# A third exponential buffer for the fourth quarter of three units of the ELU stage

### What is the reference?

```python
kv = np.einsum('bhsd,bhse->bhde', k, v)             # batch 8, heads 8, seq 576, dim 64
out = np.einsum('bhsd,bhde->bhse', q, kv)
x = out / sqrt(mean(out * out, -1) + 1e-6) * g_norm  # -> 4608 tokens x 512
x = (sigmoid(x @ w_gate) * (x @ w_val)) @ w_mid      # 512 -> 1536 -> 512
h = x @ w_in                                         # 512 -> 2048
g = np.where(h > 0.0, h, np.exp(np.minimum(h, 0.0)) - 1.0)
return g @ w_out                                     # 2048 -> 512
```

### What does the change do?

A third buffer, `e2_3`, takes the quarter "21" of three units. With the units of the stage counted from 0 to 23, these are units 19, 20 and 21: the last unit of the last group but one, and the first two of the last group. In units 20, 21 and 22 the minimum of "22" no longer waits for the store of the unit before. In its place the write of "21" waits: in unit 19 for the split of P3 (the buffer lies over the sums of the activations, which are free by then), in units 20 and 21 for the store of "21" of the unit before. SyncE waits before each store of units 20 to 22 until the same quarter's store of the unit before has landed. In the last unit the sum S2 of the output stage, which writes over the buffer's place, waits for the store of unit 21. The amount of arithmetic and of data moved is the same.

```diff
+                ("e2_3", [P, 2, NT], F32, 64 * KIB),
...
+        SPARE = range(FIRST4 - UNITS3 - 1, FIRST4 - 2)
+
+        def c21_3(n):
+
+            return e2_3 if n in SPARE else e_3[1]
...
-                src = e_3[1] if c == "21" else parts3(n)[c]
+                src = c21_3(n) if c == "21" else parts3(n)[c]
...
+                    if n - 1 in SPARE:
+                        sp.wait_ge(s_st[at], 16 * n)
                     store_elu(n, c)
...
                 act.wait_ge(s_prod, prod(n, P4))
-                act.wait_ge(s_e, comb(n - FIRST3, "22"))
-                act.activation(e1[:, :, :], pa[:, :, 0:NT], ACT.Relu, scale=-1.0).then_inc(s_neg, 1)
+                if n not in SPARE:
+                    act.wait_ge(s_e, comb(n - FIRST3, "22"))
+                elif n == SPARE[0]:
+                    act.wait_ge(s_lo, split3(NS - 1, P3))
+                else:
+                    act.wait_ge(s_st[3], 16 * n)
+                act.activation(c21_3(n)[:, :, :], pa[:, :, 0:NT], ACT.Relu, scale=-1.0).then_inc(s_neg, 1)
...
-                act.activation(e_3[1][:, :, :], e_3[1][:, :, :], ACT.Exp, scale=-1.0).then_inc(s_exp, 1)
+                act.activation(c21_3(n)[:, :, :], c21_3(n)[:, :, :], ACT.Exp, scale=-1.0).then_inc(s_exp, 1)
...
                     if i == 1:
+                        dve.wait_ge(s_st[3], 16 * (SPARE[-1] + 1))
                         sum_u2(0, "S2")
...
-                    if c == "22":
+                    if c == "22" and n - 1 not in SPARE:
                         dve.wait_ge(s_st[3], 16 * n)
...
-                dve.scalar_tensor_tensor(out=e1[:, :, :], in0=e1[:, :, :], scalar=-1.0, in1=pa[:, :, 0:NT],
+                c21 = c21_3(n)
+                dve.scalar_tensor_tensor(out=c21[:, :, :], in0=c21[:, :, :], scalar=-1.0, in1=pa[:, :, 0:NT],
                                          op0=ALU.add, op1=ALU.max).then_inc(s_c21[2], 1)
```

More of the change, by code:

```diff
@@ L184, in build @@
         with ExitStack() as stack:
-            s1b, s5b, s2b, *e_3 = view(stack, [
+            e2_3, s1b, s5b, s2b, *e_3 = view(stack, [
+                ("e2_3", [P, 2, NT], F32, 64 * KIB),
                 ("s1b", [P, 2, NT], F32, 69 * KIB),
```

### Where does the old version spend its time?

The page is one execution under the profiler, slowest core; times in us unless marked ns, Lnnn a source line. Parts: engine busy times, 40 slices in busy tenths (PEclk is TensorE's granted clock), DMA queues, the critical chain, the costliest instruction groups (busy, mean ns, idle before and its releaser), DMA issues.

```text
span 1650.8 us, 26688 instructions
## 1 busy us (share of the span) xinstructions
PE 1620.2 (98%) x10328; PEld 1539.1 (93%) x10328; DVE 1216.8 (74%) x1469; ACT 838.8 (51%) x1315; POOL 184.0 (11%) x188
## 2 busy tenths in 40 slices
PE   7999999999999999999999999999999899999998
PEld 6678999999999999999999999999999788888887
DVE  4887888885688654777777676777765788888885
ACT  7775555564456543444444554555454444444443
POOL 7763222210122000000000000000000000000000
PEclk9999999999999999999999999999999999999999
DMA  8994788879687557563333754443458644444442
GB/s 298 325 317 160 257 302 297 298 272 337 233 299 284 181 180 276 198 231 133 136 129 132 280 232 144 144 138 121 153 199 320 233 131 128 128 128 128 131 140 71
DMA packets 189757, 339.40 MB, mean 206 GB/s; under 512 B 14528, under 2 KB 132288, under 8 KB 189632
## 3 DMA queue, kind: packets, MB, share of 16 engines
q1 hardware_dynamic: 183520, 320.92, 55.7%
q10 hardware_dynamic: 6112, 16.78, 2.8%
HBM read 191.89 MB, written 145.75 MB: 205 GB/s over the span
## 4 chain that ended last, share of the span: by engine, by line
PE 81%; DMA 4%; DVE 3%; ACT 2%; issue 2%; SPq 0%; POOL 0%; ACTq 0%; DVEq 0%; POOLq 0%
PE pair L920 46%; PE pair L953 16%; PE pair L984 13%; PE pair L986 6%; DMA u_elu<-e 2%; DMA raw<-u_elu 1%; DMA weight_items<-out_x 0%; DVE ring L1412 0%; DMA weight_items<-out_w 0%; DVE s L1488 0%; DMA u_elu<-s1b 0%; DVE e L1618 0%; ACT e L1241 0%; DMA out_dram<-s 0%; DVE rinv L1388 0%
## 5 line engine op out<-in xcount | busy, mean ns | idle before, releaser
L920 PE MATMUL pair<-ring,wreg 128*128 128x384 f32 x5040 | 880.4, 335 | 5.0 <-ACT s1b L1271 3.7
L920 PEld LDWEIGHTS pair<-ring,wreg 128*128 128x128 f32 x5040 | 877.5, 189 | 7.0 <-ACT s1b L1271 4.3
L984 PE MATMUL pair<-wreg,ring 128*128 128x512 f32 x1008 | 356.7, 399 | 4.8 <-ACT s L1331 1.7
L1488 DVE TENSOR_TENSOR s<-s,pair 128x768 f32<-128x768 f32 (+1 forms) x216 | 190.9, 884 | 138.9 <-PE pair L920 105.2
L986 PE MATMUL pair<-wreg,ring 128*128 128x256 f32 x1008 | 283.1, 281 | 0.0
L953 PE MATMUL pair<-ring,wreg 128*128 128x384 f32 x1512 | 262.2, 334 | 0.0
L953 PEld LDWEIGHTS pair<-ring,wreg 128*128 128x128 f32 x1512 | 262.1, 188 | 0.0
L984 PEld LDWEIGHTS pair<-wreg,ring 128*128 128x128 f32 x1008 | 189.4, 188 | 53.2 <-ACT s L1312 2.1
L1412 DVE TENSOR_TENSOR ring<-raw,ring 128x1024 fp32r<-128x1024 f32 (+1 forms) x162 | 180.6, 1134 | 70.2 <-ACT ring L1117 55.1
L986 PEld LDWEIGHTS pair<-wreg,ring 128*128 128x128 f32 x1008 | 190.4, 189 | 0.0
L1146 ACT ACTIVATE s<-s 128x384 f32<-128x384 f32 x108 | 57.1, 529 | 180.1 <-DVE s L1488 180.1
(11 more groups left out here) (111 smaller groups left out, 1548.8 us busy)
## 6 DMA issues: line engine op xcount, KB each, us to landing
wreg<-weight_items SPq DMA_DIRECT2D x70, 512.0 KB, 6.4
raw<-u_elu SPq DMA_DIRECT2D x34, 1024.0 KB, 7.5
u_gated<-ub SPq DMA_DIRECT2D x144, 192.0 KB, 3.0
weight_items<-out_w SPq DMA_DIRECT2D x50, 512.0 KB, 4.6
weight_items<-out_x SPq DMA_DIRECT2D x48, 512.0 KB, 4.6
x_raw<-x_attention SPq DMA_DIRECT2D x48, 384.0 KB, 5.2
wreg<-weight_items ACTq DMA_DIRECT2D x28, 512.0 KB, 7.3
raw_k<-u_gated SPq DMA_DIRECT2D x6, 2304.0 KB, 8.4
```

Of the source, the lines that this page charges most:

```text
L920: mm = pe.matmul(dst[:, g, 0:NT], w[:, a, cols], ring[:, slot, b, kt, :], start=(i in STARTS and kt == a == b == 0), stop=(kt == 1 and a = ...
L984: pe.matmul(dst[:, 0, :], s[:, 0, 2 * c + kt, :], w[:, :, cols], start=(i in STARTS and c == kt == 0), stop=False, skip_group_check=True)
L1488: dve.tensor_tensor(acc, acc, pp, ALU.add).then_inc(s_comb, 1)
```

### How fast was the old version?

| | us |
|---|---|
| median of three runs | 1649.34 |
| lowest, highest | 1648.99, 1652.95 |
| the profiled execution, its own time | 1652.62 |
| its span in the trace | 1650.8 |
| TensorE busy | 1620.2 (98%) |
| VectorE busy | 1216.8 (74%) |
| ScalarE busy | 838.8 (51%) |
| mean granted TensorE clock | 0.996 |

### What happened to the run time?

Run time stayed within half a per cent, down by 0.29%.

The changed kernel took 1646.63 us, the median of 20 runs (1640.74 to 1648.86). The kernel before took 1649.84 us beside it, the median of 20 runs (1645.06 to 1654.83). The ratio of after to before is 0.9971, with a 95% interval of 0.9961 to 0.9981: the medians differ by 3.2 us, the means (1650.33 and 1645.75 us) by 4.6 us, and the ratio stands for 0.0029 x 1649.84 = 4.8 us. Both lie inside the band of 0.3% (4.95 us), the ratio barely. The profiled execution of the changed kernel took 1647.17 us, its span is 1645.2 us.

The account below looks back on a forecast made before the run. TensorE was taken to bound the ELU stage. Savings of 0.31 + 3.26 + 2.5 = 6.1 us gave 1643.3 us, or 1645.8 without the clock's part; the forecast was 1644.8 us, between 1642.3 and 1648.6.

Parts of the forecast that it names:

- The stall and its cause: Unit 21: full DMA engines make unit 20's store take 10.03 us, its minimum waits 4.32 us, TensorE stalls 3.26 us.
- The clock's 2.5 us: Behind the stall the clock falls to 0.50; the next 132 matmuls take 25.82 us instead of 23.3, losing 2.5 us.
- the sum: ELU stage: 0.31 + 3.26 + 2.5 = 6.1 us saved in all, which gives 1643.3 us.
- 0.31 us for unit 19: The same wait one unit before the 3.26 us stall costs TensorE 0.31 us, which the change removes.
- Taking less than the sum: Whole kernel: 1644.8 us, not 1643.3, since the median run may stall less and unit 22's store may cost a part.
- The way to no gain: DMA backlog delays unit 22's store or the last activation load; TensorE stalls over 3 us, clock falls: about 1650 us.

### Why was the prediction right?

The kernel became faster because TensorE no longer stands still for 3.2 us for the store of "21" of unit 20, which lands late, and so keeps its clock there. Two traces of the kernel before and three of the changed one agree on it: from the last step of unit 19 to the first copy of the output stage it took 69.07 and 67.91 us before, mean 68.5, and 63.59, 62.34 and 62.80 us after, mean 62.9. That is 5.6 us. The whole kernel went from a median of 1649.84 to 1646.63 us, a ratio of 0.9971 or 4.8 us; repeated later on it was 0.9968. The forecast was 1644.8 us within 1642.3 to 1648.6, most likely within 0.3%.

**The stall and its cause: right.** The prediction said that the store of unit 20 takes 10 us because the DMA engines are full, that the minimum of unit 21 waits for it, and that TensorE stands still behind that. In the trace of the changed kernel both waits are gone. With 1.5 MB of weights issued behind the store instead of ahead of it, in the kernel before and nothing else changed, the store landed in 6.5 us and the wait went from 4.32 to 0.68 us. What the prediction left open is which transfer is in the way. It is largely the weights: with 1 MB of the activation load moved two units later the store gained only 0.8 us. The Trainium skill, DMA: Bandwidth & Descriptors, section Queues, rings and completion order, says that SyncE and ScalarE own one ring each on the same 16 DMA engines, which take turns between them; the trace agrees as to the sharing, since loads issued by ScalarE delayed a store issued by SyncE by about 3.5 us.

**The clock's 2.5 us: right in cause, too large for the other trace, and not to be had alone.** The prediction put 2.5 of the 6.1 us to the granted clock, which fell to 0.50, its lower level of 1.2 GHz, behind the stall. In the second trace of before it fell again, to 0.56 in one window of 3 us, but the same 132 matmuls took 24.72 us and not 25.82, which makes 1.4 us. After the change it stayed at 1.00 in that place. With 32 extra matmuls that nothing reads put into the stall of the kernel before, the clock stayed up too: in that one trace the fall went with the standing still and not with the place. Yet that kernel took the same time as before (ratio 1.0, 0.9989 to 1.0011): the next store, that of unit 21, was then not landed in time, a wait of 3.43 us appeared in unit 22 where there had been none, and the clock fell there. The stall and the slow matmuls behind it had hidden that next wait: the minimum of unit 22 started 8.5 and 7.4 us after the issue of the store of unit 21 in the two traces of before, and is ready 6.5 us after it at full pace. The change takes both the stall and the fall away without this because it frees the minimum of unit 22 as well. The Trainium skill, TensorE: Matmul & The Clock Gate, section What's actually happening, says that low activity throttles the array's clock and activity releases it; the filled stall agrees with it.

**What the sum took for granted: that all three units matter in the way that it counted.** It counted 0.31 us for unit 19 and everything else for unit 20, and nothing for unit 21, whose buffer removes a wait that was not in the trace of before. This is the step that the prediction had wrong. With the buffer for unit 20 alone a wait of 2.48 us stood in unit 22 and a stall of 1.42 us behind it; the same stretch took 65.91 us, 2.6 us less than the mean of before, and the kernel gained 0.1% with an interval that reaches beyond 1 (ratio 0.999, 0.9977 to 1.0002). With units 20 and 21 the stretch took 63.87 us and the ratio was 0.9957 (0.9943 to 0.9972). So the buffer gives its gain in units 20 and 21 together, and unit 21 has some 2 us of the stretch; what unit 19 adds is 0.3 us against the one trace of the full change with the same hold in unit 23, and nothing in the times.

**Taking less than the sum: in part borne out, the exact size luck.** The sum was 6.1 us, and the forecast took 4.5. The first reason was that the median run of before may have a shorter stall or no fall of the clock. A second trace had a stall of 3.21 us and a fall that cost 1.4 us; its own sum is 0.20 + 3.21 + 1.4 = 4.8 us, so the clock's part does differ from run to run. That 4.5 comes so near to the measured 4.8 us is luck in part: the interval, 3.1 to 6.4 us, holds the full sum too. The second reason was that the store of unit 22, still in the old buffer, may cost a part. It did: it took 9.29 us, held the minimum of unit 23 for 1.24 us, and TensorE waited 1.85 us at the first copy of the output stage instead of 0.57, again with a fall of the clock, to 0.53. In two more traces of the same code this hold was nothing and 0.62 us, and TensorE's wait 0.62 and 1.10 us. With a buffer of its own for unit 22 the hold was gone in both traces of that kernel, and the wait was 0.76 and 1.11 us.

**The way to no gain: it exists, in small.** The prediction's way to no gain was that the store of unit 22 would be late and TensorE stand still for over 3 us behind it. The stall there was 1.85 us at most, not 3. That the clock fell behind it all the same shows that the bound of 3 us in that sentence had no ground.

**What stays open.** The change moved the stretch by 5.6 us and the whole by 4.8 us with an interval of 3.1 to 6.4 us, so nothing need be explained between them. The output stage adds noise of its own size: from its first copy to the last one of "21" it took 337.1 and 335.3 us before and 335.5, 335.8 and 333.9 us after, for reasons told below that also show in the kernel before. Whether the buffer for unit 22 is worth having was not settled by the times (0.9959 and 0.9954 against 0.9971 and 0.9968, intervals overlapping).

### What carries over to other kernels?

A wait that has no idle time in the trace may only be hidden by the stall ahead of it: before counting the gain of one removed stall, ask of the same wait in the next two units how long its transfer takes and how long it will have once the work runs at full pace. Here that was 9 to 10 us against 6.5. A buffer that is reused while the DMA engines are full has to be spared for as long as they are full, not only where the stall stands; here the one with the stall alone gave 0.1%, with the next one 0.4%. And a store that something waits for is worth issuing ahead of large loads that nothing waits for yet, also when another engine issues these: that alone gave 2.5 us here. The late issues must not pile up on an engine that computes.

### What did the hardware show that was not expected?

In the ELU stage and at the entry to the output stage the granted clock fell behind stalls of 3.26, 3.21, 2.37 and 1.85 us, and did not fall behind stalls of 2.43, 1.66 and 1.42 us. It also falls in the first units of the output stage, near 1300 or 1320 us, in some traces and not in others: behind stalls of 1.81 us (second trace of before), 1.88 and 1.91 us (first two of the full change), but not behind 1.74 us (first trace of before) or 2.14 and 1.79 us (third of the full change). The length of a stall alone does not tell whether it falls.

The matmuls of the output stage run at two paces, both with the granted clock at 1.00 and with nothing waited for. A unit takes 19.41 or 19.79 us, and a pair of its matmuls (512 and 256 columns) 0.346 or 0.353 us. In the first trace of before the steady units took 19.79 us; in its second trace, the same code, seven of them took 19.41 to 19.45 us, and in the third trace of the changed kernel most of them did. This makes up to some 3 us between runs of one kernel, as much as half of what the change brought, and the traces don't show what sets it.

ScalarE pays for the DMAs that it issues: when the weight loads of the kernel before were moved behind the store, five in a row took 2.70 us of its queue, and its next exponential came 1.94 us late.
